# Gated attention and two feed-forward layers: order of splits, writes and weight preparation

**Trace summary.** One profiled execution on the slowest core, in us unless ns is written; L12 is line 12 of the kernel. 1 busy time (PEld: TensorE's weight loads), 2 busy tenths in 40 slices (PEclk: granted clock), 3 DMA queues, 4 the chain that ended last, 5 costly groups with the idle time before them and its releaser, 6 DMA issues.

```text
span 1066.0 us, 24096 instructions
## 1 busy us (share of the span) xinstructions
PE 956.0 (90%) x9864; PEld 928.5 (87%) x9864; DVE 595.5 (56%) x1177; ACT 437.8 (41%) x849; POOL 254.3 (24%) x296
## 2 busy tenths in 40 slices
PE   0056697799999998999999999999999999999998
PEld 0055587798998998999999999999999999999998
DVE  6667587576775875767854467433333333333332
ACT  1012354344454454555554554333333333333333
POOL 5454242513513425124130133210101010100000
PEclk9999899899999999999999999999999999999999
DMA  9476464345245352453343224000000000000000
GB/s 229 114 158 150 93 129 103 72 107 132 58 90 127 80 123 66 87 123 76 60 114 65 58 67 126 1 1 24 23 1 23 1 23 1 23 1 23 1 23 23
DMA packets 164910, 74.62 MB, mean 70 GB/s; under 512 B 132864, under 2 KB 150976, under 8 KB 164800
## 3 DMA queue, kind: packets, MB, share of 16 engines
q1 hardware_dynamic: 161296, 69.54, 27.4%
q10 hardware_dynamic: 3504, 3.54, 1.6%
HBM read 51.12 MB, written 20.74 MB: 67 GB/s over the span
## 4 chain that ended last, share of the span: by engine, by line
PE 74%; issue 8%; POOL 7%; DVE 5%; SPq 2%; DMA 2%; ACT 1%; ACTq 0%; POOLq 0%; DVEq 0%
PE h_ps L591 12%; PE acc_ps L591 11%; PE acc_ps L592 11%; PE acc_ps L593 11%; PE h_ps L593 11%; PE h_ps L592 11%; PE at_ps L533 2%; POOL x_mid L1004 2%; POOL ba L1010 2%; PE at_ps L479 1%; DVE prod L813 1%; PE at_ps L498 1%; PE at_ps L512 1%; DMA d_e<-prod 1%; SPq L303 1%
## 5 line engine op out<-in xcount | busy, mean ns | idle before, releaser
L937 DVE SCALAR_TENSOR_TENSOR h_ps<-g,h_ps 128x384 f32<-128x384 f32 x256 | 143.6, 561 | 295.3 <-ACT g L734 178.1
L657 ACT ACTIVATE g_hi<-h_ps 128x384 fp32r<-128x384 f32 x256 | 125.5, 490 | 167.3 <-DVE h_ps L937 167.3
L591 PE MATMUL h_ps<-x_hi,wa_hi 128*128 128x384 f32 x384 | 134.6, 351 | 16.2 <-POOL x_lo L1072 16.1
L734 ACT ACTIVATE g<-h_ps,half_bias 128x384 f32<-128x384 f32 x128 | 74.5, 582 | 170.5 <-PE h_ps L593 170.4
L591 PE MATMUL acc_ps<-g_hi,wb_hi 128*128 128x384 f32 x384 | 137.7, 359 | 1.2 <-DVE wb_lo L894 1.2
L592 PE MATMUL acc_ps<-g_lo,wb_hi 128*128 128x384 f32 x384 | 131.3, 342 | 0.0
L593 PE MATMUL acc_ps<-g_hi,wb_lo 128*128 128x384 f32 x384 | 131.2, 342 | 0.0
L593 PE MATMUL h_ps<-x_hi,wa_lo 128*128 128x384 f32 x384 | 130.2, 339 | 0.0
L592 PE MATMUL h_ps<-x_lo,wa_hi 128*128 128x384 f32 x384 | 130.1, 339 | 0.0
L729 ACT ACTIVATE g<-h_ps,half_bias 128x384 f32<-128x384 f32 x128 | 74.4, 581 | 133.5 <-PE h_ps L593 133.0
L593 PE MATMUL acc_ps<-wa_hi,g_lo 128*128 128x384 f32 x384 | 128.3, 334 | 0.0
(11 more groups left out here) (129 smaller groups left out, 1733.6 us busy)
## 6 DMA issues: line engine op xcount, KB each, us to landing
pT<-d_p SPq DMA_DIRECT2D x32, 168.0 KB, 3.0
x_mid<-in_k SPq DMA_DIRECT2D x32, 144.0 KB, 3.5
d_k<-x_mid SPq DMA_DIRECT2D x16, 288.0 KB, 2.5
d_e<-prod SPq DMA_DIRECT2D x16, 288.0 KB, 2.8
kS<-d_e SPq DMA_DIRECT2D x64, 72.0 KB, 2.5
tm<-d_q SPq DMA_DIRECT2D x64, 72.0 KB, 2.5
tm<-d_k SPq DMA_DIRECT2D x64, 72.0 KB, 2.4
ba<-in_alpha SPq DMA_DIRECT2D x30, 144.0 KB, 3.6
```

The source lines that it names most:

```text
L591: nc.tensor.matmul(out_ap, hi_l, hi_r, start=start, stop=False, skip_group_check=True)
L657: return nc.scalar.activation(dst, src, ACT.Copy, **kw)
L734: nc.scalar.activation(g[:, s % 2, :], h_ps[:, s % HBANKS, 0:U], ACT.Relu, bias=half_bias[:, 1:2], scale=1.0).then_inc(s_sq, 1)
L937: nc.vector.scalar_tensor_tensor(full, g[:, s % 2, :], ops[0], full, ops[1], ops[2]).then_inc(s_g, 1)
```

**Timings so far.**

- median time: 1066.72 us
- profiled execution: time / span: 1067.82 / 1066.0 us
- TensorE matmul busy: 956.0 us (90%)
- VectorE / ScalarE / GpSimd busy: 595.5 (56%) / 437.8 (41%) / 254.3 us (24%)
- mean granted TensorE clock: 0.986

**Computes.**

```python
def _attn_ref(q, k, v, alpha):              # 4 x 8 x 768 x 48
    state = zeros((B, H, D, D))
    for t in range(S):
        state = alpha[:, :, t, :, None] * state + einsum('bhd,bhe->bhde', k[:, :, t], v[:, :, t])
        y[:, :, t] = einsum('bhd,bhde->bhe', q[:, :, t], state)
# x: y as 3072 tokens x 384
def _moe_ref(x, w_in, w_out):               # 384 x 2048, 2048 x 384
    h = x @ w_in                            # g = h (h >= 1), 0 (h <= -1), (h + 1)^2 / 4 between
    return g @ w_out
def _moe2_ref(x, w_in, w_out):
    h = x @ w_in
    return (h * clip(h + 3, 0, 6) / 6) @ w_out
```

**Modification.** Three things move. GpSimd's low halves of the input go from slots 8, 11, 12 to slots 8, 10, 12, and stand ahead of the decay products of their slot. For blocks 0 and 1 SyncE writes the key ends before the next block's alpha is loaded and before the sums are written; for block 0 the first pair's queries and keys are also read back before its key ends. The split of weight group 3 goes from slot (0, 1) to slot (-1, 5).

```diff
--- before.py
+++ after.py
@@ -234,7 +234,7 @@
             return sum(STAGED_BYTES[i] for i in range(j + 1) if i % STAGES == j % STAGES)
 
 
-        W_SPLIT = {(-2, 11): 0, (-2, 12): 1, (-2, 13): 2, (0, 1): 3, (0, 3): 4, (0, 5): 5, (0, 8): 6, (0, 11): 7}
+        W_SPLIT = {(-2, 11): 0, (-2, 12): 1, (-2, 13): 2, (-1, 5): 3, (0, 3): 4, (0, 5): 5, (0, 8): 6, (0, 11): 7}
 
         def rows_of(src, first, step, n):
 
@@ -409,16 +409,20 @@
                         load_v(n)
                     write_k(b)
                     write_q(b)
-                    if unit_ok(b + 1):
-                        next_alpha(b + 1)
-                    if b:
+                    if b >= 2:
+                        if unit_ok(b + 1):
+                            next_alpha(b + 1)
                         write_S(b)
                     write_e(b)
+                    if b == 0:
+                        load_tm(n)
                     load_kS(n)
-                    load_tm(n)
+                    if b:
+                        load_tm(n)
                     if b + 1 == UNITS - 1:
                         next_k(b + 1)
-                    if b == 0:
+                    if b < 2:
+                        next_alpha(b + 1)
                         write_S(b)
                     load_S(n)
                     if b:
@@ -1100,6 +1104,8 @@
                         from_chunk(k + 1)
                 elif unit_ok(a) and part == 0:
                     from_chunk(PAIRS * a + k)
+                if unit_ok(a) and s in (8, 10, 12):
+                    input_chunk(a, s // 2 - 4)
                 for b, i in rows_at(u, s):
                     if i < 3:
                         decay_keys(b, i + 1)
@@ -1111,8 +1117,6 @@
                         over_second(b)
                     if i == 11:
                         over_third(b)
-                if unit_ok(a) and s in (8, 11, 12):
-                    input_chunk(a, {8: 0, 11: 1, 12: 2}[s])
                 if unit_ok(u + 2) and s == 14:
                     tables(u + 2)
                 if u == UNITS - 1:
```

**Effect.** The edit saved 2.4% of the run time.

The changed kernel takes 1041.14 us (1040.29 to 1041.98) against 1067.2 us for the kernel before on the same chip: a ratio of 0.9757 (95% interval 0.974 to 0.9774), 26 us faster. The profiled execution took 1040.29 us with a span of 1038.5 us, 27.5 us shorter than that of before.

A forecast was written before the change was run, and what follows sets the result against it. TensorE was taken to bound the kernel, losing time to late operands in units 0 to 4. Terms 6 + 8 + 4.5 + 2.5 + 1 - 2 = 20 us gave 1047 us, 8 times in 10 between 1038 and 1057.

The forecast's parts named there:

- The input splits: GpSimd's low-half waits, units 0 to 4: 6 us of the 9.0 us wait, plus 8 us for the three other waits.
- The earlier writes of the key ends for blocks 0 and 1: Block 1's 5.7 us key-ends wait goes, 4.5 us kept as sums come later; opening's first pair starts earlier, 1 us.
- The loss that was subtracted: Block 1's sums come later once key ends leave first, so only 4.5 us of the 5.7 us wait is counted.
- The earlier split of weight group 3: Frees VectorE some 2.6 us ahead of the 4.3 us kept-scores wait: 2.5 us gained, 2 us lost in the opening.
- The cost in the opening: Moved weight split costs VectorE up to 2.6 us in the opening, where its rows pace unit 0's start; 2 us counted.
- the term for the start of unit 0: Writes and weight split around the opening and unit 0's start: 4.5 + 2.5 + 1 - 2, together 6 us.
- The rival: VectorE's rows pace throughout, all gains lost, 2.6 us opening cost stays: 1069.5 us; no own chance, slower overall 0.05.

**Why the prediction was right in direction and range, and 6 us short.**

The forecast was 1047 us, between 1038 and 1057; measured were 1041.14 us.

**The main cause.** About half of the gain or more comes from one instruction. GpSimd splits the third chunk of the next unit's input, which TensorE needs to begin that unit. It stood in program order behind a decay product that waits for VectorE, and VectorE was waiting, until 189.1 us, for key ends to be written out to memory. The high half was written from 178.7 us, the low half only from 191.4, and TensorE idled 9.0 us; in three later units the same order cost 2.3 us each. With that one split alone moved ahead of the products the kernel ran in 1052.46 us against 1069.09 (16.6 us faster), and with all three moved in 1055.51 against 1070.68 (15.2 us). With everything else of the change, but all three splits put back, 12.5 us of the gain were missing.

**The input splits, forecast at 6 + 8 = 14 us: right in size, in part by luck.** The four waits went. VectorE's stall for the key ends stayed, as forecast, and gave back a wait of 3.5 us for its low half of the activations; 3 of the 9.0 us had been held back for it. On top of the other parts the move brought 12.5 us, 1.5 less than forecast. Two things that the forecast did not have work against each other. The half clock behind the wait of 9.0 us, up to 2.3 us, was not priced. Against it the split of the second chunk, moved one slot earlier, came to run beside a VectorE product of 128 x 768, which took 2.05 instead of 1.08 us, and TensorE then waited about 1.2 us for kept scores in each of units 1 to 4. With only the third chunk's split moved these four waits were absent, and the gain was still 16.6 us. In the changed kernel unit 1 became 3.0 us longer, and units 2, 3 and 4 became 2.9, 2.9 and 0.5 us shorter: 3.3 us over the four units, where the forecast had counted 8 us for the three waits of 2.3 us less 3 us for the stall.

**The earlier writes of the key ends for blocks 0 and 1, forecast at 4.5 + 1 = 5.5 us: too small.** Alone they brought 11.1 us. The wait of 5.7 us for block 1's key ends went, as forecast. The loss that was subtracted because the sums now leave later did not come: with the writes alone VectorE took the kept scores at 122.6 us instead of 131.3. Block 0's new order alone gave 1.7 us.

**The earlier split of weight group 3, forecast at 2.5 - 2 = 0.5 us net: too small.** Alone it brought 7.0 us. The cost in the opening was over-estimated: unit 0 began 0.3 us later in that trace, not 2 us. The split, 1.75 us long there, stands where VectorE had been idle for 1.29 us in the kernel before, while TensorE transposes the pair that VectorE needs next. The wait of 4.3 us that it stood in front of fell to 0.2 us.

**The step that failed** is the term for the start of unit 0: writes and weight split were forecast at 6 us together and brought 13.9 us when made together, 7.9 us more. By estimate, 1.2 us (5.7 - 4.5) were subtracted for late sums that cost nothing, 1.8 us (4.3 - 2.5) are the rest of the wait for kept scores, 1.7 us (2 - 0.3) were charged to the opening for the split, 0.7 us (1.7 - 1) are the opening's earlier end, and up to 3.3 us are the low clock, which was not priced there at all. These sum to 8.7 us, within the interval of the measured gain (12 to 15 us where 6 were forecast). With the 1.5 us that the input splits fell short, 7.9 - 1.5 = 6.4 us, this is the 6 us by which the forecast missed. In the kernel before, the granted clock of TensorE was at half (1.2 of 2.4 GHz) behind each of the waits of 5.7, 4.3 and 9.0 us. Three stretches of that kernel, right after them (length; PE, PEld, DVE, ACT, POOL busy; granted clock; DMA share; GB/s):

```profile
115.20:118.50 3.30, 3.30 (x34) 3.21 (x35) 1.65 (x7) 0.00 (x0) 0.00 (x0) 0.50 0.73 147
132.30:135.70 3.40, 3.40 (x64) 3.31 (x61) 3.24 (x7) 0.49 (x1) 2.46 (x2) 0.52 1.06 177
192.40:197.00 4.60, 4.59 (x15) 4.50 (x16) 2.02 (x4) 1.76 (x4) 0.69 (x1) 0.50 0.65 142
```

TensorE was busy through all of them at half speed, which is up to 11.3 / 2 = 5.7 us of work lost, (3.3 + 3.4) / 2 = 3.3 us of it at the start of unit 0. Each of the three shorter waits had such a stretch too: a clock of 0.98 over a unit of about 71 us is 0.02 x 71 = 1.4 us. Together that is by estimate some 10 us beside 26 us of waits; TensorE's busy time, with the same instructions, fell by 8.6 us (956.0 to 947.4). New waits of some 10 us in the changed kernel stand against the 26. In the kernel after only one such stretch is left inside the units, behind the 3.5 us wait:

```profile
179.00:182.00 3.00, 3.00 (x11) 3.00 (x10) 2.96 (x5) 1.74 (x4) 2.45 (x2) 0.50 0.79 173
```

The forecast had seen 0.98 against 1.00 in the later units and counted it there, but it counted none for unit 0, whose mean clock rose from 0.91 to 1.00. The Trainium skill, page "TensorE: Matmul & The Clock Gate", section "Terms", prices time at a reduced clock as that time multiplied by (1 - K/N), a half at half rate; the halving used here is the same estimate. Its section "HAM oscillation — how this bites in real kernels" describes waits for data after which the next work starts at the low clock; this case's trace agrees for these three waits, with 0.50, 0.52 and 0.50 behind them. Behind the 3.5 us wait the next work did not start slow: its products came 0.17 to 0.18 us apart between 178.17 and 178.69 us, and 0.32 us apart from 178.90 us on.

The rival, that VectorE's rows would be the pace everywhere and only the cost in the opening would stay (1069.5 us; 1066.7 + 2.6 is 1069.3), did not hold: unit 0 has VectorE busy for 55.8 of 71 us in the kernel after, and TensorE for 67.0.

What stays open: the writes alone (11.1 us) and the weight split alone (7.0 us) sum to more than both together (13.9 us). What the low clock cost is an estimate from these stretches; no run took it away by itself. The two edits shorten the same stretch at the start of unit 0, and with the writes alone the wait for kept scores had already shrunk from 4.3 to 3.0 us; beyond that the overlap was not taken apart, nor the share of the earlier weight load from that of VectorE's freed time.

**What to carry to other kernels.**

On an engine that helps several others, look at what stands in order in front of the operand of the bottleneck engine: if that waits for something else, move the ready work ahead of it. Here one instruction of 1 us, moved ahead of two that it does not depend on, gave 16.6 us. Move only what was late: the second chunk's split was not, and moved one slot earlier it slowed a VectorE product and brought four waits of about 1.2 us. Price a wait of TensorE with the stretch at half clock behind it, as read from the granted clock right after the wait. And put preparation work where its engine is idle anyway, not in front of the bottleneck's next operand.

**What the runs showed of the hardware.**

In the kernel before, the granted clock was at half for 3.3 to 4.6 us of busy time after the waits of 4.3 to 9.0 us. Short waits did not all do this: a wait of 2.35 us in the kernel before was followed by 3.5 us at a mean of 0.55, but around a wait of 2.2 us in the kernel after (188 to 194 us) the clock read 1.00. What parts the two was not tested.

At the start of unit 0 the profile gives full clock (1.00 from 98.7 to 103 us in the kernel after), yet the products of 384 columns begin 0.32 us apart, where they are 0.17 us apart later. TensorE's timeline of the kernel after:

```profile
99.99 0.52 PE L595 MATMUL h_ps<-x_hi,wa_hi 128*128 128x384 f32 x1
100.31 0.52 PE L596 MATMUL h_ps<-x_lo,wa_hi 128*128 128x384 f32 x1
...
171.48 0.33 PE L597 MATMUL h_ps<-x_hi,wa_lo 128*128 128x384 f32 x1
171.65 0.33 PE L595 MATMUL h_ps<-x_hi,wa_hi 128*128 128x384 f32 x1
```

The spacing of the products, not the clock column alone, tells the speed there; the kernel before has the same 0.32 us from 101.56 us on. Work on GpSimd can lengthen work on VectorE that runs beside it. A product of 128 x 768 on VectorE took 1.08 us, and 2.05 us with a GpSimd split of 1.01 us beside it; with that split in its old slot it took 1.09 us. The weight split of 128 x 1536 elements on VectorE took 1.75 us in the opening of the kernel after, and 2.95 us at 127.51 us in the kernel before, where GpSimd was at work beside it throughout; that this is the same effect was not tested. In the opening a GpSimd instruction ran beside the split as well, and there it was the GpSimd instruction that took longer, 1.81 us instead of 0.85.
